# SBUF-to-SBUF exponents' rows for the first batch's second span, and weight pieces one tile later, in an mLSTM + MoE kernel

## The edit

The exponents' rows of the first batch's second span (for tiles 3 to 5) are copied from `parts` to `exp_l[1]` and `exp_r[1]` inside SBUF, by eight small transfers instead of four read from DRAM: six issued by SyncE, two by ScalarE at the start of tile 2. The store of `parts` to DRAM stays, for the later batches; SyncE now waits for its landing at tile 2, not at tile 0. SyncE fetches weight piece i at tile 3i+1 instead of 3i (the first one was fetched ahead of the tiles), and its splits on ScalarE and GpSimd stand in tile 3i+3 instead of 3i+2; the last one comes behind the tiles.

```diff
-        FIRST_EXPONENTS = 6 * 16
+        FIRST_EXPONENTS = 6 * 16, 8 * 16
...
-        def first_columns(eng, j, done):
+        def first_columns(eng, half, j, done):
             for par in range(2):
                 row = par * DP + j * NP
-                eng.dma_start(exp_l[0][row:row + NP, :].bitcast(F32),
-                              parts[par:H:2, 2 + j, 0:SPAN].bitcast(F32)).then_inc(done, 16)
-
-        def first_rows(eng, j):
+                eng.dma_start(exp_l[half][row:row + NP, :].bitcast(F32),
+                              parts[par:H:2, 2 + j, half * SPAN:(half + 1) * SPAN].bitcast(F32)).then_inc(done, 16)
+
+        def first_rows(eng, half, j):
             for par in range(2):
                 row = par * DP + H + j
-                eng.dma_start(exp_r[0][row:row + 1, :, :].bitcast(F32),
-                              parts[par:H:2, j, 0:SPAN].bitcast(F32)).then_inc(exp_in[0], 16)
+                eng.dma_start(exp_r[half][row:row + 1, :, :].bitcast(F32),
+                              parts[par:H:2, j, half * SPAN:(half + 1) * SPAN].bitcast(F32)).then_inc(exp_in[half], 16)
...
         # SyncE, ahead of the tiles
-            weights(0)
+            sp.wait_ge(exp_const, 4)
+            sp.wait_ge(parts_hi, 3)
+            first_rows(sp, 1, 0)
+            sp.wait_ge(parts_hi, 4)
+            first_columns(sp, 1, 0, exp_in[1])
             sp.wait_ge(rows_step, ALL_ROWS)
+            first_columns(sp, 1, 1, exp_in[1])
             sp.dma_start(part_rows.rearrange("j r t -> r j t"), parts[:].bitcast(F32)).then_inc(parts_out, 16)
...
         # SyncE, per tile
                 if g + RING < G:
                     next_rows(g)
-                if g == 0:
-                    sp.wait_ge(exp_const, 4)
+                if g == RING - 1:
                     sp.wait_ge(parts_out, 16)
-                    load_exponents(0, 1)
-                elif g % RING == RING - 1 and g // RING + 2 < G // RING:
+                if g % RING == RING - 1 and g // RING + 2 < G // RING:
                     next_exponents(g)
                 if g > 1:
                     finished(g - 2)
                 if 0 < g <= G - RING:
                     next_values(g - 1)
-                if g % RING == 0 and g > 0:
+                if g % RING == 1:
                     weights(g // RING)
...
         # GpSimd
+            def split(i):
+                pool.wait_ge(pieces.hi_ok, i + 1)
+                pieces.split_lo(True, i, 0, W_in).then_inc(pieces.ok, 1)
...
-                if u == RING - 1:
-
-                    pool.wait_ge(pieces.hi_ok, i + 1)
-                    pieces.split_lo(True, i, 0, W_in).then_inc(pieces.ok, 1)
+                if u == 0 and g > 0:
+                    split(g // RING - 1)
...
             tiles(pool, body)
+            split(G // RING - 1)
             tables.by_gpsimd(pool)
...
         # ScalarE
+            def split(i):
+                act.wait_ge(pieces.stage_in[0], i * UPS + UPS)
+                pieces.split_hi(True, i, 0, W_in).then_inc(pieces.hi_ok, 1)
...
                 if g >= 2:
                     out_gate(g, u, i)
+                if g == 2:
+                    act.wait_ge(rows_step, ALL_ROWS)
+                    first_rows(act, 1, 1)
...
-                if u == RING - 1:
-
-                    act.wait_ge(pieces.stage_in[0], i * UPS + UPS)
-                    pieces.split_hi(True, i, 0, W_in).then_inc(pieces.hi_ok, 1)
+                if u == 0 and g > 0:
+                    split(g // RING - 1)
...
             tiles(act, body)
+            split(G // RING - 1)
             for g in (G - 2, G - 1):
                 transposed(g, g % RING)
...
         # TensorE
-                    pe.wait_ge(exp_in[half], b * EXPONENTS + (EXPONENTS if half else FIRST_EXPONENTS))
+                    pe.wait_ge(exp_in[half], b * EXPONENTS + FIRST_EXPONENTS[half])
```

More of the change, by code:

```diff
@@ L274, in _ @@
             sp.wait_ge(parts_hi, 1)
-            first_rows(sp, 0)
+            first_rows(sp, 0, 0)
             sp.wait_ge(parts_hi, 2)
-            first_columns(sp, 0, exp_in[0])
+            first_columns(sp, 0, 0, exp_in[0])
             load_out_gates(0, 1, 1)
@@ L363, in _ @@
             pool.wait_ge(rows_step, C_LO)
-            first_columns(pool, 1, columns_in)
+            first_columns(pool, 0, 1, columns_in)
             pool.wait_ge(wg_zero, 1)
@@ L625, in _ @@
             act.wait_ge(rows_step, A_LO)
-            first_rows(act, 1)
+            first_rows(act, 0, 1)
             out_gate(0, 0, 0)
```

## What the kernel has to compute

```python
# q, k, v, o_gate: (4, 8, 768, 40); i_gate, f_gate: (4, 8, 768)
def _attn_ref(q, k, v, i_gate, f_gate, o_gate):
    for t in range(S):                                   # per batch and head
        m_new = np.maximum(f_gate[:, :, t] + m, i_gate[:, :, t])
        f_stab = np.exp(f_gate[:, :, t] + m - m_new)
        i_stab = np.exp(i_gate[:, :, t] - m_new)
        m = m_new
        C = f_stab[:, :, None, None] * C + i_stab[:, :, None, None] * np.einsum('bhd,bhe->bhde', vt, kt)
        n = f_stab[:, :, None] * n + i_stab[:, :, None] * kt
        h_tilde = np.einsum('bhde,bhe->bhd', C, qt)
        denom = np.maximum(np.abs(np.einsum('bhd,bhd->bh', n, qt)[:, :, None]), 1.0)
        y[:, :, t] = h_tilde / (1.0 + np.exp(-o_gate[:, :, t])) / denom

def reference(**kwargs):
    x = y.transpose(0, 2, 1, 3).reshape(3072, 320)
    x = _moe_ref(x)      # 8 experts, 384 tokens each, greedy over sorted logits; relu(x @ w1[e]) @ w2[e]
    return _moe2_ref(x)  # g = elu(x @ w_in);  g @ w_out;  w_in (320, 2048)
```

## The kernel as it stood

| | before |
|---|---|
| median of 3 runs | 802.26 us (799.51 to 803.13) |
| profiled execution: its time, and the span of its trace | 799.73 us, 798.0 us |
| PE / DVE / ACT / POOL busy | 96% / 66% / 59% / 49% |
| mean granted TensorE clock | 0.992 |

### Profiler output for the unedited kernel

How to read it: one execution, slowest core, us unless ns; L and a number is a source line. 1 busy time by engine, 2 the same in 40 slices (tenths; PEclk the granted TensorE clock), 3 DMA queues, 4 the chain that set the end, 5 groups by cost and what they waited for, 6 DMA issues and landing times.

```text
span 798.0 us, 18419 instructions
## 1 busy us (share of the span) xinstructions
PE 765.9 (96%) x6783; PEld 703.6 (88%) x6783; DVE 522.8 (66%) x1437; ACT 470.1 (59%) x1003; POOL 393.2 (49%) x468
## 2 busy tenths in 40 slices
PE   8898999899999999999999999999999999999995
PEld 8787878778789898999999899999998999999894
DVE  8778688768677658657765776486568646451441
ACT  7565556223268727762885488267728763892673
POOL 6546455453417724651665076436624660673233
PEclk9999999999999999999999999999999999999998
DMA  9999899144112220212121121202121211211000
GB/s 136 172 195 186 157 175 183 43 124 132 53 48 75 65 72 26 68 47 72 49 60 56 47 72 51 85 22 71 51 72 41 65 54 52 69 54 42 1 1 25
DMA packets 137777, 61.17 MB, mean 77 GB/s; under 512 B 104472, under 2 KB 135960, under 8 KB 137688
## 3 DMA queue, kind: packets, MB, share of 16 engines
q1 hardware_dynamic: 113368, 48.66, 26.3%
q0 software_dynamic: 2464, 7.89, 3.1%
q10 hardware_dynamic: 21856, 3.45, 3.1%
HBM read 51.67 MB, written 8.26 MB: 75 GB/s over the span
## 4 chain that ended last, share of the span: by engine, by line
PE 65%; ACT 6%; DVE 4%; issue 2%; POOL 1%; DMA 1%; ACTq 0%; SPq 0%; POOLq 0%
PE bank L1966 7%; PE bank L2061 7%; PE bank L1967 7%; PE bank L1973 7%; PE bank L2063 6%; PE bank L2062 6%; PE bank L1975 3%; PE bank L1974 3%; PE bank L2019 3%; PE bank L2021 3%; PE bank L2020 3%; PE bank L1899 2%; PE bank L2007 2%; PE bank L2004 1%; ACT unit L1819 1%
## 5 line engine op out<-in xcount | busy, mean ns | idle before, releaser
L1358 POOL TENSOR_TENSOR gl_lo<-unit,gl_hi 128x384 fp32r<-128x384 f32 x128 | 130.7, 1021 | 267.1 <-ACT gl_hi L1835 267.0
L2061 PE MATMUL bank<-Wo_hi,gl_hi 128*128 128x320 f32 x384 | 124.8, 325 | 0.6 <-POOL gl_lo L1358 0.6
L2063 PE MATMUL bank<-Wo_hi,gl_lo 128*128 128x320 f32 x384 | 118.6, 309 | 0.0
L2062 PE MATMUL bank<-Wo_lo,gl_hi 128*128 128x320 f32 x384 | 118.3, 308 | 0.0
L1799 ACT ACTIVATE hid_hi<-bank 128x384 fp32r<-128x384 f32 x64 | 31.4, 491 | 129.6 <-PE bank L1975 129.6
L1633 DVE SCALAR_TENSOR_TENSOR unit<-bank,unit 128x384 f32<-128x384 f32 x104 | 57.8, 556 | 73.7 <-ACT bank L1828 73.7
L1816 ACT ACTIVATE unit<-bank 128x384 f32<-128x384 f32 x128 | 62.3, 487 | 48.7 <-PE bank L1975 39.4
L1966 PE MATMUL bank<-x_hi,Wi_hi 128*128 128x384 f32 x224 | 80.2, 358 | 2.4 <-DVE unit L1636 1.6
L1967 PE MATMUL bank<-x_hi,Wi_lo 128*128 128x384 f32 x224 | 75.7, 338 | 0.0
L2061 PEld LDWEIGHTS bank<-Wo_hi,gl_hi 128*128 128x128 f32 x384 | 72.6, 189 | 3.1 <-POOL gl_lo L1358 3.1
L1636 DVE TENSOR_TENSOR unit<-unit,bank 128x384 f32<-128x384 f32 x128 | 70.9, 554 | 4.4
(11 more groups left out here) (303 smaller groups left out, 2051.1 us busy)
## 6 DMA issues: line engine op xcount, KB each, us to landing
stage<-in_moe_w_dram SPq DMA_DIRECT2D x32, 320.0 KB, 2.9
stage<-in_moe_w_dram SPq DMA_DIRECT2D x32, 256.0 KB, 2.6
stage<-in_moe_w_dram SPq DMA_DIRECT2D x96, 64.0 KB, 2.4
k_in<-in_k_dram SPq DMA_DIRECT2D x24, 160.0 KB, 4.4
q_in<-in_q_dram SPq DMA_DIRECT2D x24, 160.0 KB, 4.6
v_in<-in_v_dram SPq DMA_DIRECT2D x24, 160.0 KB, 4.1
x_rows<-xt SPq DMA_DIRECT2D x24, 160.0 KB, 3.5
o_in<-in_o_gate_dram ACTq DMA_DIRECT2D x21, 160.0 KB, 4.1
```

The lines of the kernel that those rows point to most:

```text
L1358: nc.gpsimd.tensor_tensor(gl_lo[:, b, :], ex[:, b, :], gl_hi[:, b, :].bitcast(F32), ALU.subtract).then_inc(gl_ok, 1)
L2061: nc.tensor.matmul(acc[j][:, 0:DM], gl_hi[:, f % RG, t_], Wo_hi[:, f, :], start=(f == 0), stop=False)
L2062: nc.tensor.matmul(acc[j][:, 0:DM], gl_hi[:, f % RG, t_], Wo_lo[:, f, :], start=False, stop=False)
L2063: return nc.tensor.matmul(acc[j][:, 0:DM], gl_lo[:, f % RG, t_], Wo_hi[:, f, :], start=False, stop=(f == NF2 - 1))
```

## Timing with the edit

Run time went up by 0.67%.

The changed kernel took 808.26 us (806.15 to 808.79, six runs), the kernel before 802.69 us beside it: a ratio of 1.0067, 95% interval 1.0049 to 1.0084. It is 5.6 us slower. The profiled execution after took 808.31 us, its span is 806.6 us. The profiled execution of before, 799.73 us, lies at the low end of its runs, so the two are compared here only up to the end of the mixer.

A forecast was written before the change was run, and what follows sets the result against it. TensorE, nearly without pause in the mixer, was taken as the bound, with routing and experts following in a chain. Gain: 2.80 + 1.55 = 4.35 us, minus 1.1, so 3.2 us less: 799.0 us, between 796.5 and 802.2 us.

The forecast's parts named there:

- moving the splits by a tile changes neither work nor traffic, and I count nothing for it: In the mixer, the weight splits standing one tile later were counted as costing and gaining nothing.
- The expected gain: At tile 3, removing the exponents' DRAM round trip saves at most 4.35 us, 3.2 us after the deduction.
- a pause of 2.80 us: TensorE's wait at tile 3 for the exponents' rows from DRAM, starting at 28.21 instead of 25.41 us.
- 1.55 us of slow clock: Tile 3, exponents to scores, needs 5.66 us against tile 2's 4.11 us; this excess was claimed as recoverable.
- 1.1 us taken off for late loads: Deduction at tile 3: queries due 1.0 us late, small copies meeting full transfer engines, first weight piece gone in return.
- The mis-sized term: Landing of tile 3's queries: issued at 21.56 us, 4.8 us to land, due at about 26.4 us.
- The other reason given for late loads: Around tile 3, the new small copies are issued between 19 and 22 us into already full transfer engines.
- The relief from the first weight piece: The first weight piece no longer stands before tile 3's loads; set against the late loads, without its own size.
- The last split, said to fall into idle time,: Behind the mixer's tiles, the last split falls where ScalarE and GpSimd idle; nothing counted for it.
- The strongest way to the other side,: Extra issues at tile 2 delay loads, weights collide with tiles 4 and 5: about 804 us; slower by over 0.5%: 0.07.

## Review

### Why the prediction was wrong

It said 799.0 us, between 796.5 and 802.2 us, and gave slower a chance of 0.07; the kernel took 808.26 us.

It was wrong in its mechanism, not only in its number.

**The main cause: GpSimd's split now stands beside VectorE's finish of a tile, or pushes GpSimd's next reads beside it, and the two engines shut each other out.** The step that failed was "moving the splits by a tile changes neither work nor traffic, and I count nothing for it". The work is the same, but its neighbour is not. The five VectorE instructions that finish a tile take 1.39 us in nearly all tiles before. In the first tile of a span, where the split now stands, they take 2.33 to 2.75 us: beside the split itself in most, in two beside GpSimd's product `kw` of the next tile, which the split has made late. They feed the transposes on TensorE, whose products waited 5.1 us in nine waits for them, where before they had not waited; the second tiles of the spans from tile 7 on lose 5.14 us together, part of one of them (tile 10) to ScalarE, whose half of the split waited 2.14 us for its piece. With the split replaced by memsets that keep GpSimd busy for as long but read nothing from SBUF, the finish at the tile compared was 1.39 us again and the kernel took 803.24 us, a ratio of 1.0005 (0.9984 to 1.0025) to the kernel before. Of what its profiled execution won back up to the routing, 6.13 us, 1.10 us came at tiles 3 and 4, where the clock did not fall, and is not shown to be the split's. With the weight part of the change alone it took 805.64 us, 3.5 us over the kernel before, and TensorE's waits for the finish were 5.4 us. With pieces 1 to 7 fetched and split as before, and only the first piece and the copies as changed, those tiles lost nothing; that kernel still took 805.43 us, and its routing began 2.5 us later than before: 1.2 us lost by tile 4, and 2.9 us in tiles where the splits waited for the late first piece and its followers, less the 1.4 us of tile 12's clock.

The rows of before held the warning, at the place where the split stood beside a finish, in tile 2:

```profile
25.31 1.27 POOL L1051 TENSOR_TENSOR Wi_lo<-stage,Wi_hi 128x512 fp32r<-128x512 f32 x1
...
26.53 0.73 POOL L1054 TENSOR_TENSOR Wi_hi<-stage,Wi_hi 128x256 fp32r<-128x256 f32 x1
...
26.66 0.63 DVE L484 TENSOR_SCALAR den<-num 128x8 f32<-128x8 f32 x1
...
28.04 0.97 DVE L498 TENSOR_TENSOR xt<-yn,rden 128x320 f32<-128x320 f32 x1
```

The medians of these two VectorE lines are 0.16 and 0.49 us. The Trainium skill states the mechanism, in the page "SBUF — State Buffer", section "Who interferes with whom": a VectorE instruction with two SBUF inputs contends with a GpSimd instruction that reads SBUF, and not with one that only writes it. The trace agrees: `xt` took 0.73 us beside `kw` and 0.49 us beside a memset. The first `den` has one SBUF input, so that sentence does not cover it; it was stretched beside the split (0.53 us against 0.16 us) and a little beside a memset (0.34 us).

**The expected gain: right in size, but another wait stood right behind it.** The sum was a pause of 2.80 us plus 1.55 us of slow clock, 4.35 us, and 1.1 us taken off for late loads. With tile 3's keys and queries issued ahead of the new copies, tile 3 lost its pause and took 4.59 us less than before, so the sum holds. In the change itself nothing of it came: the exponents were there at 25.43 us, and TensorE waited 3.90 us for the queries. The mis-sized term was their landing. The prediction took 4.8 us, the median of four loads, and put it at 26.4 us. The landing times of this one load, before and after, and the transposes that needed it before, are:

```profile
q_in<-in_q_dram SPq DMA_DIRECT2D x1, 160.0 KB, 6.3
```

```profile
q_in<-in_q_dram SPq DMA_DIRECT2D x1, 160.0 KB, 7.1
```

```profile
28.93 1.12 PE L690 MATMUL bank<-ident,k_in 128*128 128x128 f32 x4
```

Before, it was issued at 21.56 us and landed at 27.9 us, 1.1 us ahead of those transposes: so much of the pause was to be had without moving that load, not 2.80 us. After, it was issued 1.1 us later, behind six small copies and the store, which is later too, and landed at 29.8 us. The other reason given for late loads, transfer engines that are full from 19 to 22 us, was read from stretches that begin at 25.40 us; in 19 to 22 us their busy share was 0.82 before and 0.35 after.

The 1.55 us of slow clock is no fixed price. Tile 3's scores came at 33.0 to 35.8 us in the profiled executions of the changed kernel and of four variants with the same start, at 33.87 us before. The earliest is the one with the memsets: behind its pause of 3.24 us the granted clock stayed at 1.00. In the changed kernel, behind 3.90 us, it was 0.88 from 25.40 to 30.80 us and 0.76 up to 35.20 us, and tile 3 lost 1.06 us. With one profiled execution each, it is open how often the clock falls there.

**The relief from the first weight piece** was told as a help only ("no longer stands in front of those loads"). It turned into a wait as soon as tile 3 ran on time: with the queries first, ScalarE waited 5.32 us for that piece, tile 4 took 6.70 us longer, and the kernel took 807.56 us.

**The last split, said to fall into idle time,** did cost: from the last tile's scores to the routing 10.48 us instead of 9.77 us in the changed kernel, 10.32 us with the weight part alone and 9.60 us with the memsets. VectorE, finishing the last two tiles, is not idle there.

**The strongest way to the other side,** late loads and weights that collide with them, ending at about 804 us, was the right story for tile 3, and for 1.06 us of the loss (its scores at 34.93 us against 33.87 us). Of the 5.83 us by which the routing begins later in the profiled execution, 1.06 us is this, 0.32 us is tile 4, behind the first stretched finish, 3.74 us the tiles from there to 23 (5.14 us of losses, less mainly the 1.43 us of tile 12, where the clock had fallen before), and 0.71 us the end. The medians differ by 5.6 us. Behind the mixer the two executions differ by another 2.8 us, within the 3.1 us by which the same work varies there, so no loss is shown behind the mixer.

### What to carry to other kernels

Before moving work "for free" on GpSimd, look at what VectorE does in that stretch, and at what GpSimd does next, which the move makes late. In the rows of the kernel as it is, look for a VectorE line whose longest time is twice its median or more: here that was where the two already met. When a wait is taken away, look up the landing of every other input of the same step, each by its own row and not by a median, since the next one may be a few tenths of a microsecond behind. A test that moves a consumer must move its load too, or it measures the load.

### What the runs showed of the hardware

Where VectorE and GpSimd met, the one that came second seems to stand until the other's instruction ends, instead of running slower by a share. In the changed kernel at tile 15 `den` ends at 106.62 + 0.53 = 107.15 us, and the split's first instruction at 105.85 + 1.28 = 107.13 us; the second `den` ends at 107.47 + 0.69 = 108.16 us, the split's second instruction at 107.09 + 1.05 = 108.14 us. GpSimd pays too: the latter took 1.05 us with `yn` beside it, 0.73 us in the median before. For the longer instructions the picture is less sharp: `xt` ends 0.35 us behind `kw`, though alone it takes 0.49 us. The reciprocal, with one input, took 0.20 us in all 24 tiles, whatever stood beside it. The Trainium skill says the same of instructions with two SBUF inputs in the page "SBUF — State Buffer", section "SBUF: two separate sides": whichever starts first gets the shared ports for the whole instruction, and the other blocks.

With the memsets, which only write, `xt` and `yn` kept their time, but the first `den`, with one input, did not: it took 0.34 us instead of 0.16 us and ended at 103.75 us, the second memset at 103.72 us. So a write on GpSimd is not free of cost for every VectorE instruction.

TensorE's clock did not answer every pause alike: behind a pause of 3.24 us at tile 3 the granted clock stayed at 1.00 in one execution, while behind 2.80 us in another it was 0.76 in the stretch around it; and at tile 12, behind the same 1.98 us, it was 0.51 before and 1.00 after.
